# Two expert layers: tiles of 128 tokens with TensorE transposes, against units of 256 tokens with stationary w1 and VectorE's block transpose

## The chip, the cores and the metric

One core of one Trainium2 chip runs the whole kernel. The metric is device time in microseconds: 1581.32 us is the median of three runs of the kernel before (1579.66 to 1583.49). A profile is one further execution, with every instruction and its waits recorded.

## The reference

A linear-attention block over 8 batches of 8 heads (576 tokens, head dimension 64) gives 4608 rows of 512 numbers. Two mixture-of-experts layers of 8 experts follow. Each sends a row to the one expert with the largest gate logit.

```python
def _moe2_ref(x, w_gate, w1, w2):            # the first layer also multiplies by a sigmoid output gate
    logits = x @ w_gate                       # 4608 x 8
    expert_idx = np.argmax(logits, axis=1)
    ...                                       # gate_w: the softmax probability of that expert
    for e in range(E):
        xe = x[expert_idx == e]
        h = np.maximum(xe @ w1[e], 0.0)       # w1: 512 x 1024
        ye = h @ w2[e]                        # w2: 1024 x 512
        out[mask] = gate_w[mask, None] * ye
```

With the reference's inputs (seed 0) the experts get 754, 436, 681, 421, 364, 417, 537 and 998 rows in the first layer, that is 6, 4, 6, 4, 3, 4, 5 and 8 tiles of 128. In the second they get 852, 273, 572, 335, 915, 484, 677 and 500 rows, 7, 3, 5, 3, 8, 4, 6 and 4 tiles. Both layers have 40 tiles.

## The kernel before

Attention runs first, 32 pairs of heads through all engines. The routed rows go to a table in HBM (`routed`), one region an expert, by indirect DMA from GpSimd (POOL). The weights of an expert (w1 and w2, 128 x 8192 numbers, 4 MB) come in four pieces of 1 MB. ScalarE (ACT) writes their rounded part `w_hi` (L499) and VectorE (DVE) the rest `w_lo` (L775), while the expert before is computed. Each fp32 product is made of three matmuls: high by high, high by low, low by high.

The expert layers loop over experts (`expert_loops`, L267) and, inside, over tiles of 128 tokens. For a tile, TensorE (PE) does this (L1135 to L1156):

- `rows_T`, L1083: four transposes of the tile's rows `xs` (one DMA, L360, loaded them) into PSUM. ACT copies them to `xT_hi` (L585), DVE writes `xT_lo` (L887).
- `first_product`, L1108 to L1110: 24 matmuls with a block of xT stationary and 512 columns of w1 moving. The result h has tokens on partitions, so ACT applies relu into `h_sb` (L589).
- `h_T`, L1116: eight transposes of `h_sb` in two groups of four, then ACT (L594) and DVE (L894) write `hT_hi` and `hT_lo`.
- `second_product`, L1126 to L1128: 24 matmuls with hT stationary and 512 columns of w2 moving. DVE scales the result by the gate into `ys` (L917 to L920).

In the first layer a tile also routes the tile before it into the second layer: PE transposes `ys` (L1089), makes logits (L1095) and ranks (L1100); DVE chooses (L860 to L868) and places (L874 to L881); POOL scatters (L400). Order on each engine is the order of the code; semaphores alone tie the engines. After the last tile of the first layer the second layer's plan is made from the counts (`make_plan`, L829), and POOL ends every expert's region with a row block that belongs to nobody (`send_fill`).

Of the kernel before, what the change touches and what calls it, by code (L numbers as in the profile page):

```python
# [33 lines left out]
P = 128  # L34
# [4 lines left out]
def build_program(nc, qk_in, v_in, v_last_in, consts_in, w12, out, B, H, S, D, E):  # L39
# [19 lines left out]
    NOBODY = float(1 << 20)  # L59
    WCOL = w12.shape[1]  # L60
    PIECES = 4
    PC = WCOL // PIECES
# [5 lines left out]
    with ctx:  # L68
# [46 lines left out]
        plan = [sb(f"plan{l}", [1, 3 * E], I32) for l in range(2)]  # L115

        xs = sb("xs", [P, ROW])
        meta = sb("meta", [P, 2])
        meta_next = sb("meta_next", [P, 2])
        ys = sb("ys", [P, ROW])  # L120
        ys_out = sb("ys_out", [P, ROW])
        yT = sb("yT", [P, KT, P])
        id_i = sb("id_i", [P, 1], I32)
        raw = sb("raw", [P, WCOL])
        w_hi, w_lo = [[sb(f"w_{n}0", [P, WCOL], F32R)] for n in ("hi", "lo")]

# [18 lines left out]
        xT_hi, xT_lo = [sb(f"xT_{n}", [P, KT, P], F32R) for n in ("hi", "lo")]  # L145
        h_sb = sb("h_sb", [P, FF])
        hT_hi, hT_lo = [sb(f"hT_{n}", [P, FT, P], F32R) for n in ("hi", "lo")]
        for n, w in (("hi", w_hi), ("lo", w_lo)):
            w.append(sb(f"w_{n}1", [P, WCOL], F32R))

        def w1_of(w):
            return w[:, 0:KT * FF].rearrange("p (k f) -> p k f", f=FF)

# [23 lines left out]
        ps_T = bank(0)  # L177
        ps_H = [bank(1), bank(2)]
        ps_HT = [bank(3), bank(4)]
        ps_Y = bank(5)  # L180
        ps_YT = bank(6)
        ps_L = bank(7, E)
        ps_R = bank(7, 2 * E)
# [44 lines left out]
        s_raw = sem("s_raw")  # L228
# [4 lines left out]
        s_meta = [sem(f"s_meta{l}") for l in range(2)]  # L233
# [4 lines left out]
        s_Hsb = [sem(f"s_Hsb{l}") for l in range(2)]  # L238
        s_HT = [sem(f"s_HT{l}") for l in range(2)]
# [24 lines left out]
        REFILL = 2  # L264
        MADE = 12

        def expert_loops(eng, l, body, start=None, wait=True, end=None):  # L267

            if wait:
                eng.wait_ge(s_plan[l], 1)  # L270
            with eng.Fori(0, E // 2) as pair:
                for par in range(2):
                    n = eng.value_load(plan[l][0:1, bass.ds(pair * 2 + par, 1)], min_val=1, max_val=CAP // P)
                    s0 = eng.value_load(plan[l][0:1, bass.ds(pair * 2 + (par + E), 1)], min_val=0, max_val=CAP // P + E)
                    if start is not None:
                        start(par, pair, s0)
                    with eng.Fori(0, n) as j:
                        body(par, pair, s0 + j, j)
                    if end is not None:
                        end(par, pair, n)  # L280

        def all_tiles(eng, l):

            return eng.value_load(plan[l][0:1, 3 * E - 1:3 * E], min_val=E, max_val=CAP // P + E)
# [7 lines left out]
        def load_piece(eng, c, g):  # L292

            eng.dma_start(raw[:, bass.ds(c * PC, PC)], w12[bass.ds(g * P, P), bass.ds(c * PC, PC)]).then_inc(s_raw, 16)

# [6 lines left out]

        def within(c):

            return nc.s_assert_within(c, 0, PIECES - 1, skip_runtime_bounds_check_because="the branch bounds it")

        @block.sync
        def _(sp):
# [24 lines left out]
            pairs_loaded = 1  # L333
            for c in range(PIECES):
                load_pairs(pairs_loaded, pairs_loaded + 2)
                pairs_loaded += 2
                load_piece(sp, c, 0)
            load_pairs(pairs_loaded, HEADS // 4)

            for c in range(PIECES):  # L340
                sp.wait_ge(s_wlo, c + 1)
                load_piece(sp, c, 1)

            for l in range(2):
                sp.wait_ge(s_plan[l], 1)

                if l == 0:
                    sp.wait_ge(s_sent, 16 * B * RT)
                else:
                    wait_alone(sp, s_sent2, (all_tiles(sp, 0) + 2) * 16)  # L350
                sp.wait_ge(s_fill_first[l], 16)

                def other_fills(par, pair, s0, l=l):
                    if par == 1:
                        sp.wait_ge(s_fill[l], 16 * (E - 1))

                def load_rows(par, pair, s, j, l=l):

                    sp.wait_ge(s_xsfree[l], s + 1)
                    sp.dma_start(xs[:, :], routed[l][bass.ds((pair * 2 + par) * CAP + j * P, P), :]).then_inc(s_xs[l], 16)  # L360
# [3 lines left out]
                n = all_tiles(sp, l)  # L364
                sp.wait_ge(s_xsfree[l], n + 1)
                sp.dma_start(xs[:, :], routed[l][0:P, :]).then_inc(s_xs[l], 16)
                wait_alone(sp, s_xs[l], (n + 1) * 16)
# [3 lines left out]
        def _(pool):  # L371
# [16 lines left out]
            g.memset(ys_out[:, :], 0.0).then_inc(s_fresh, 1)  # L388
            g.memset(ys[:, :], 0.0).then_inc(s_fresh, 1)
            pool.wait_ge(s_fresh, 4)  # L390
            g.memset(nobody_row[:, ID:ID + 1], NOBODY).then_inc(s_made, 1)
            g.memset(ys[:, ID:ID + 1], NOBODY).then_inc(s_made, 1)
# [15 lines left out]
            def split_lo_first(c):  # L408
                pool.wait_ge(s_whi, c + 1)
                cols = slice(c * PC, (c + 1) * PC)  # L410
                g.tensor_tensor(w_lo[0][:, cols], raw[:, cols], w_hi[0][:, cols], ALU.subtract).then_inc(s_wlo, 1)

            with pool.Fori(0, B - 2) as b:
# [19 lines left out]
            def send_next(par, pair, s, j):  # L433
                wait_alone(pool, s_ysout, s + 1)
                wait_alone(pool, s_pos2, s + 1)
                scatter(routed[1], last_row, pos_i[:, 0:1], ys_out[:, :], s_sent2)

            expert_loops(pool, 0, send_next)
            n = all_tiles(pool, 0)
            send_next(0, 0, n, 0)  # L440
            send_fill(1)

            def send_out(par, pair, s, j):
                wait_alone(pool, s_ys[1], s + 1)
                scatter(out, last_token, id_i[:, 0:1], ys[:, 0:DM], s_out)

            expert_loops(pool, 1, send_out)
            n = all_tiles(pool, 1)
            send_out(0, 0, n, 0)
            pool.wait_ge(s_out, n * 16 + 16)  # L450
# [3 lines left out]
        def _(act):  # L454
# [41 lines left out]
            def split_hi(c, g, par):  # L496

                act.wait_ge(s_raw, g * (PIECES * 16) + 2 * PIECES * 16)
                a.activation(w_hi[1 - par][:, bass.ds(c * PC, PC)], raw[:, bass.ds(c * PC, PC)], ACT.Copy).then_inc(s_whi, 1)  # L499

            def split_next(l, par, pair, j):

                g = pair * 2 + (l * E + par)
                with has_next(act, l, par, pair):
                    with act.If(j < PIECES // 2):
                        for h in range(2):
                            split_hi(within(j * 2 + h), g, par)

            def refill(l, par, pair):

                g = pair * 2 + (l * E + par)
                for c in range(PIECES):
                    act.wait_ge(s_wlo, g * PIECES + c + (PIECES + 1))
                    load_piece(act, c, nc.s_assert_within(
                        g + 2, 0, 2 * E - 1, skip_runtime_bounds_check_because="the branch bounds it"))

            def refill_guard(l, pair):

                guard = ExitStack()
                if l == 1:  # L520
                    guard.enter_context(act.If(pair < E // 2 - 1))
                return guard

            def split_rest(l, par, pair, n):

# [686 lines left out]
```

## Time and profile before

| what | us |
|---|---|
| timed runs, median of 3 | 1581.32 |
| profiled execution, own time | 1583.56 |
| its span, first to last instruction | 1581.8 |
| PE busy in the span | 1516.5 (96%) |
| DVE busy | 846.4 (54%) |
| ACT busy | 616.5 (39%) |
| POOL busy | 208.4 (13%) |

The page divides the span into engines, then gives the chain of work that ended last and the costliest groups of instructions. "Busy" of a matmul is its whole passage through the array, and several are in flight together, so the step from one start to the next in the timeline is what a matmul costs in a stream. The bracket behind a row is the time that the engine stood idle before it, and what ended that.

### The profile page before, as it was taken

How to read it: one execution, taken by the hardware profiler on the slowest of the kernel's cores; microseconds unless marked ns; L12 is line 12 of the kernel's file. 1: busy time of each engine (PE TensorE's matmuls, PEld its weight loads, DVE VectorE, ACT ScalarE, POOL GpSimd, SP SyncE). 2: the span in 40 equal slices, each digit the busy share in tenths (PEclk: the TensorE clock that was granted, in tenths of full speed). 3: DMA queues.
4: the chain of work that ended last, by engine and by line, in shares of the span. 5: the costliest groups of instructions: out<-in, count | busy, mean ns of one | idle time of the engine just before them, and what ended most of it. 6: DMA issues, size and time to landing. Idle time of an engine off the chain costs nothing.

```text
span 1581.8 us, 27887 instructions
## 1 busy us (share of the span) xinstructions
PE 1516.5 (96%) x9414; PEld 1325.5 (84%) x9415; DVE 846.4 (54%) x2117; ACT 616.5 (39%) x977; POOL 208.4 (13%) x165
## 2 busy tenths in 40 slices
PE   7999999999994999999999999978999999999996
PEld 7999999999993888888888888866888888888885
DVE  5677777777752646555566646444235345243321
ACT  4445445545541424434344424323234244243321
POOL 0001101100135101101111101012011111011100
PEclk9999999999995999999999999998999999999998
DMA  3323324323324222230333132212313334113110
GB/s 99 103 76 119 121 75 132 97 78 85 106 94 153 107 74 82 95 145 32 147 141 130 54 147 76 100 45 77 153 45 141 146 126 168 47 35 145 47 43 26
DMA packets 79418, 154.60 MB, mean 98 GB/s; under 512 B 40348, under 2 KB 44444, under 8 KB 71200
## 3 DMA queue, kind: packets, MB, share of 16 engines
q1 hardware_dynamic: 60064, 62.03, 13.6%
q10 hardware_dynamic: 8208, 59.00, 9.3%
q0 software_dynamic: 11120, 33.24, 5.4%
q8 instruction: 14, 0.23, 0.1%
q14 instruction: 12, 0.10, 0.0%
HBM read 121.01 MB, written 37.24 MB: 100 GB/s over the span
## 4 chain that ended last, share of the span: by engine, by line
PE 95%; DVE 2%; DMA 1%; issue 1%; POOL 0%; SPq 0%; ACT 0%; DVEq 0%; POOLq 0%; ACTq 0%
PE ps L1026 10%; PE ps L1126 10%; PE ps L1108 9%; PE ps L1110 9%; PE ps L1109 9%; PE ps L1128 9%; PE ps L1127 9%; PE ps L996 7%; PE ps L1116 4%; PE ps L968 3%; PE ps L1083 2%; PE ps L969 2%; PE ps L970 2%; PE ps L1095 2%; PE ps L982 2%; PE ps L1089 1%
## 5 line engine op out<-in xcount | busy, mean ns | idle before, releaser
L589 ACT ACTIVATE h_sb<-ps 128x512 f32<-128x512 f32 x160 | 95.7, 598 | 509.2 <-PE ps L1110 509.2
L1126 PE MATMUL ps<-w_hi,hT_hi 128*128 128x512 f32 x640 | 263.6, 412 | 0.0
L1108 PE MATMUL ps<-w_hi,xT_hi 128*128 128x512 f32 x640 | 259.2, 405 | 3.0 <-DVE xT_lo L887 3.0
L1110 PE MATMUL ps<-w_hi,xT_lo 128*128 128x512 f32 x640 | 252.4, 394 | 0.0
L1109 PE MATMUL ps<-w_lo,xT_hi 128*128 128x512 f32 x640 | 251.3, 393 | 0.0
L1128 PE MATMUL ps<-w_hi,hT_lo 128*128 128x512 f32 x640 | 250.0, 391 | 0.0
L1127 PE MATMUL ps<-w_lo,hT_hi 128*128 128x512 f32 x640 | 249.4, 390 | 0.0
L894 DVE TENSOR_TENSOR hT_lo<-ps,hT_hi 128x512 fp32r<-128x512 f32 x160 | 110.4, 690 | 250.7 <-ACT hT_hi L594 250.7
L1026 PE MATMUL ps<-kv_sb,q_feat 128*128 128x81 f32 (+1 forms) x1280 | 157.5, 276 | 0.8 <-DVE kv_sb L692 0.3
L1026 PEld LDWEIGHTS ps<-kv_sb,q_feat 128*128 128x128 f32 (+1 forms) x1280 | 144.0, 184 | 12.4 <-issue 3.1
L775 DVE TENSOR_TENSOR w_lo<-raw,w_hi x60 | 137.6, 2293 | 31.3 <-ACT w_hi L499 19.6
L1108 PEld LDWEIGHTS ps<-w_hi,xT_hi 128*128 128x128 f32 x640 | 121.6, 190 | 26.4 <-DVE xT_lo L887 3.8
L1110 PEld LDWEIGHTS ps<-w_hi,xT_lo 128*128 128x128 f32 x640 | 121.5, 190 | 26.3
L1128 PEld LDWEIGHTS ps<-w_hi,hT_lo 128*128 128x128 f32 x640 | 120.1, 188 | 26.3
L1109 PEld LDWEIGHTS ps<-w_lo,xT_hi 128*128 128x128 f32 x640 | 121.9, 190 | 22.9
L594 ACT ACTIVATE hT_hi<-ps 128x512 fp32r<-128x512 f32 x160 | 95.6, 597 | 116.3 <-PE ps L1116 116.3
L1127 PEld LDWEIGHTS ps<-w_lo,hT_hi 128*128 128x128 f32 x640 | 120.8, 189 | 19.6
L1126 PEld LDWEIGHTS ps<-w_hi,hT_hi 128*128 128x128 f32 x640 | 120.4, 188 | 19.1
L400 POOL DMA_INDIRECT routed<-ys_out,pos_i x41 | 65.5, 1598 | 493.5 <-DVE pos_i L881 493.5
L400 POOL DMA_INDIRECT out<-ys,id_i x41 | 65.5, 1598 | 431.7 <-DVE ys L920 419.1
L996 PE MATMUL ps<-vv,k_feat 128*128 128x65 f32 x1024 | 121.5, 272 | 0.0
L996 PEld LDWEIGHTS ps<-vv,k_feat 128*128 128x128 f32 x1024 | 119.7, 192 | 0.0
(150 smaller groups left out, 2287.9 us busy)
## 6 DMA issues: line engine op xcount, KB each, us to landing
raw<-w ACTq DMA_DIRECT2D x56, 1024.0 KB, 8.3
xs<-routed SPq DMA_DIRECT2D x82, 264.0 KB, 2.7
qk<-qk_in SPq DMA_DIRECT2D x64, 320.0 KB, 4.0
vv<-v_in SPq DMA_DIRECT2D x32, 256.0 KB, 3.3
raw<-w SPq DMA_DIRECT2D x8, 1024.0 KB, 6.0
v_last<-v_last_in SPq DMA_DIRECT2D x32, 64.0 KB, 2.8
routed<-ys_out,pos_i POOLq DMA_INDIRECT x41, 4.2
out<-ys,id_i POOLq DMA_INDIRECT x41, 3.9
```

Source lines behind the costliest of these rows:

```text
L400: g.indirect_dma_start(dst, bass.IndirectOffsetOnAxis(index, 0), src, None, bounds_check=last, oob_is_err=False).then_inc(done, 16)
L589: a.activation(h_sb[:, half * BANK:(half + 1) * BANK], ps_H[half], ACT.Relu).then_inc(s_Hsb[l], 1)
L775: v_.tensor_tensor(w_lo[1 - par][:, cols], raw[:, cols], w_hi[1 - par][:, cols], ALU.subtract).then_inc(s_wlo, 1)
L894: v_.tensor_tensor(x, ps_HT[half], hi, ALU.subtract).then_inc(s_HTlo[l], 1)
L996: last = t_.matmul(ps_kv[:, half, hh * VW:(hh + 1) * VW], k_feat[:, half, 2 * t + hh, :], vv[:, par, (hh * FULL + t) * VW + hh:(hh * FULL ...
L1026: last = t_.matmul(o, q_t, kv_rows[:, half, hh * KW:(hh + 1) * KW], start=(half == 0), stop=(half == 1))
L1108: t_.matmul(ps_H[half], xT_hi[:, k, :], hi[:, k, cols], start=(k == 0), stop=False)
L1109: t_.matmul(ps_H[half], xT_hi[:, k, :], lo[:, k, cols], start=False, stop=False)
L1110: last = t_.matmul(ps_H[half], xT_lo[:, k, :], hi[:, k, cols], start=False, stop=(k == KT - 1))
L1126: t_.matmul(ps_Y, hT_hi[:, f, :], hi[:, f, :], start=(f == 0), stop=False)
L1127: t_.matmul(ps_Y, hT_hi[:, f, :], lo[:, f, :], start=False, stop=False)
L1128: last = t_.matmul(ps_Y, hT_lo[:, f, :], hi[:, f, :], start=False, stop=(f == FT - 1))
```

## The change

- **Units.** The loop takes 256 tokens (a unit of width 2) at a time. An expert with an odd number of tiles ends with a unit of 128 tokens (width 1, the new `If`). An expert counts for at least two tiles. That makes 19 double and 2 single units in the first layer, 18 and 4 in the second.
- **First product.** A block of w1 (128 x 128) is stationary and 256 tokens of xT move (128 in a single unit): 96 matmuls a unit. The result is already hT, so `h_T` and the relu copy go. ACT applies relu into `hT_hi` and DVE computes max(h, 0) minus `hT_hi`. Three PSUM banks take the four quarters in turn.
- **Rows.** They come in five DMAs, four column quarters of 32 partitions each and the two bookkeeping columns. DVE transposes 32 x 32 blocks, two instructions of 128 x 512 a unit. Rows of w1 are permuted on the host to fit. PE's `rows_T` goes.
- **Weights.** Raw weights share their bytes with `w_lo`, two sets. SP issues the pieces of expert g+1 from the first unit of expert g, after waits for that memory. All four pieces are split in an expert's first unit. The second expert's weights are loaded at the start of each layer.
- **Second product and routing** take the two halves of a unit in turn, with a PSUM bank each. Routing works on two tiles at once.
- During attention, SP writes a nobody block into each region's second tile (16 DMAs).

```diff
-                    n = eng.value_load(plan[l][0:1, bass.ds(pair * 2 + par, 1)], min_val=1, max_val=CAP // P)
-                    s0 = eng.value_load(plan[l][0:1, bass.ds(pair * 2 + (par + E), 1)], min_val=0, max_val=CAP // P + E)
+                    n = eng.value_load(plan[l][0:1, bass.ds(pair * 2 + par, 1)], min_val=1, max_val=CAP // (2 * P))
+                    u0 = eng.value_load(plan[l][0:1, bass.ds(pair * 2 + (par + E), 1)], min_val=0, max_val=UNITS)
+                    odd = eng.value_load(plan[l][0:1, bass.ds(pair * 2 + (par + 3 * E), 1)], min_val=0, max_val=1)
                     if start is not None:
-                        start(par, pair, s0)
+                        start(par, pair, u0)
                     with eng.Fori(0, n) as j:
-                        body(par, pair, s0 + j, j)
+                        body(2, par, pair, u0 + j, j, u0)
+                    with eng.If(odd > 0):
+                        body(1, par, pair, u0 + n, n, u0)
...
+            sp.wait_ge(s_made, MADE)
+            for l in range(2):
+                for e in range(E):
+                    sp.dma_start(routed[l][e * CAP + P:e * CAP + 2 * P, :], nobody_row[:, :]).then_inc(s_pre[l], 16)
+                load_pairs(pairs_loaded, pairs_loaded + 1)
+                pairs_loaded += 1
...
+            sp.wait_ge(s_lgsb, B)
+            sp.wait_ge(s_xold, B)
             for c in range(PIECES):
-                sp.wait_ge(s_wlo, c + 1)
-                load_piece(sp, c, 1)
+                load_piece(sp, c, 1, 1)
+
+            def load_blocks(row, w, l):
+                sp.dma_start(xs_meta[:, 0:w, :], routed[l][bass.ds(row, w * P), ID:SC + 1].rearrange("(t p) d -> p t d", p=P)).then_inc(s_xs[l], 16)
+                for q in range(NQ):
+                    sp.dma_start(xs[q * Q:(q + 1) * Q, 0:w * NQ, :],
+                                 routed[l][bass.ds(row, w * P), q * P:(q + 1) * P].rearrange("(a t) d -> t a d", t=Q)).then_inc(s_xs[l], 16)
...
+                    n = all_units(sp, 0)
+                    wait_alone(sp, s_Y[0], n * 2)
+                    sp.wait_ge(s_wlo, (E + 1) * PIECES)
+                    for c in range(PIECES):
+                        load_piece(sp, c, E + 1, 1)
+                    wait_alone(sp, s_sent2, n * 32 + 48)
...
+                def load_rows(w, par, pair, u, j, u0, l=l):
+
+                    sp.wait_ge(s_xsfree[l], u + 1)
+                    load_blocks((pair * 2 + par) * CAP + j * (2 * P), w, l)
+                    if w == 2:
+                        with sp.If(j < 1):
+                            refill(par, pair, u0, l)
...
+                        wait_alone(sp, s_wlo, g * PIECES + PIECES // 2)
+                        wait_alone(sp, s_H[l], u0 * 4)
+                        for c in range(PIECES // 2):
+                            load_piece(sp, c, nxt, 1 - par)
+                        wait_alone(sp, s_wlo, g * PIECES + PIECES)
+                        wait_alone(sp, s_Y[l], u0 * 2)
+                        for c in range(PIECES // 2, PIECES):
...
+                def xT_hi_part(u, t, l=l):
+                    act.wait_ge(s_T[l], u * 2 + (t + 1))
+                    a.activation(x_block(xT_hi, t), xs_block(t), ACT.Copy).then_inc(s_Thi[l], 1)
+
+                def hT_hi_part(u, q, w, l=l):
+                    act.wait_ge(s_H[l], u * 4 + (q + 1))
+                    a.activation(hT_hi[:, 2 * q:2 * q + 2, 0:w * P],
+                                 h_block(q, w), ACT.Relu).then_inc(s_HThi[l], 1)
...
+                def xT_lo_part(u, t, l=l):
+                    dve.wait_ge(s_Thi[l], u * 2 + (t + 1))
+                    v_.tensor_tensor(x_block(xT_lo, t), xs_block(t), x_block(xT_hi, t),
+                                     ALU.subtract).then_inc(s_Tlo[l], 1)
+
+                def rows_T(u, t, l=l):
+                    if t == 0:
+                        dve.wait_ge(s_xs[l], (u + 1) * (XS_DMAS * 16))
+                    half = slice(t * NQ, (t + 1) * NQ)
+                    v_.transpose(xs_t[:, half, :].rearrange("p a d -> p (a d)"),
+                                 xs[:, half, :].rearrange("p a d -> p (a d)")).then_inc(s_T[l], 1)
+
+                def hT_lo_part(u, q, w, l=l):
+                    dve.wait_ge(s_HThi[l], u * 4 + (q + 1))
+                    v_.scalar_tensor_tensor(hT_lo[:, 2 * q:2 * q + 2, 0:w * P], h_block(q, w), 0.0,
+                                            hT_hi[:, 2 * q:2 * q + 2, 0:w * P], ALU.max, ALU.subtract).then_inc(s_HTlo[l], 1)
...
+                    hT_lo_part(u, 0, w)
+                    hT_lo_part(u, 1, w)
+                    split_next(w, l, par, pair, j, 0)
+                    hT_lo_part(u, 2, w)
                     if l == 0:
+                        take_logits(u)
+                        choose_next(u)
+                    split_next(w, l, par, pair, j, 1)
+                    hT_lo_part(u, 3, w)
+                    rows_T(u + 1, 0)
+                    rows_T(u + 1, 1)
+                    split_next(w, l, par, pair, j, 2)
+                    xT_lo_part(u + 1, 0)
                     if l == 0:
+                        route_b_next(u)
+                    evict(u, 0, w)
+                    xT_lo_part(u + 1, 1)
+                    split_next(w, l, par, pair, j, 3)
+                    evict(u, 1, w)
+                    dve.wait_ge(s_ys[l], u * 2 + 4)
+                    take_meta(u + 1)
...
+                    if q == 0:
+                        pe.wait_ge(s_Tlo[l], u * 2 + 2)
+                    elif q == 3:
+                        pe.wait_ge(s_HTlo[l], u * 4 + 1)
+                    for f in (2 * q, 2 * q + 1):
+                        o = h_block(q, w)[:, f % 2, :]
+                        cols = slice(f * P, (f + 1) * P)
+                        for k in range(KT):
+                            t_.matmul(o, hi[:, k, cols], xT_hi[:, k, 0:w * P], start=(k == 0), stop=False)
+                            t_.matmul(o, lo[:, k, cols], xT_hi[:, k, 0:w * P], start=False, stop=False)
+                            last = t_.matmul(o, hi[:, k, cols], xT_lo[:, k, 0:w * P], start=False, stop=(k == KT - 1))
+                    last.then_inc(s_H[l], 1)
...
+                    first_product(u, 0, w, par)
                     if l == 0:
+                        next_T(u, 0)
+                    first_product(u, 1, w, par)
                     if l == 0:
+                        next_T(u, 1)
+                    first_product(u, 2, w, par)
+                    if l == 0:
+                        next_logits(u)
+                    first_product(u, 3, w, par)
+                    second_product(u, 0, w, par, range(0, FT // 2))
+                    if l == 0:
+                        next_ranks(u)
+                    second_product(u, 0, w, par, range(FT // 2, FT))
+                    if w == 2:
+                        second_product(u, 1, w, par, range(0, FT))
...
```

PE in the second layer before, in the second half of a tile (`ps` is PSUM, `h_sb` the relu result, `xs` the rows):

```order
L1110 MATMUL ps<-w_hi,xT_lo 128x512
L1081 ISA
L1083 MATMUL ps<-ident,xs 128x128 x4
L1126 MATMUL ps<-w_hi,hT_hi 128x512
L1127 MATMUL ps<-w_lo,hT_hi 128x512
L1128 MATMUL ps<-w_hi,hT_lo 128x512
L1114 REGISTER_ALU
L1116 MATMUL ps<-ident,h_sb 128x128 x4
L1126 MATMUL ps<-w_hi,hT_hi 128x512
```

The same engine now, where the first product of a unit of 256 ends in the first layer and the second begins:

```order
L1164 MATMUL ps<-xT_hi,w_hi 128x256
L1165 MATMUL ps<-xT_hi,w_lo 128x256
L1166 MATMUL ps<-xT_lo,w_hi 128x256
L1178 MATMUL ps<-w_hi,hT_hi 128x512
L1179 MATMUL ps<-w_lo,hT_hi 128x512
L1180 MATMUL ps<-w_hi,hT_lo 128x512
```

The transposes of `xs` and `h_sb` between the products are gone, and w1 matmuls are half as wide.

DVE at the end of a single unit in the first layer now (`xT_lo` belongs to the unit that follows, `s_Y0` counts finished second products):

```order
L919 CAST pos_i<-pos 128x2 [waits s_link]
L945 COPY ys<-meta 128x1 [waits s_ysout,s_xsfree0]
L947 MEMSET ys 128x1
L952 ISA
L954 TENSOR_SCALAR ys<-ps,meta 128x512 [waits s_Y0]
L922 REGISTER_ALU
L923 TENSOR_TENSOR xT_lo<-xs_t,xT_hi 128x4x128 [waits s_Thi0]
L952 REGISTER_ALU
L956 MEMSET away 128x1 [waits s_Y0]
```

And before, in a tile of the first layer, where the next tile's `xT_lo` stands right behind `hT_lo`, some twenty rows ahead of the wait for the second product (`s_Y0`):

```order
L890 REGISTER_ALU
L894 TENSOR_TENSOR hT_lo<-ps,hT_hi 128x512 [waits s_HThi0]
L884 REGISTER_ALU
L887 TENSOR_TENSOR xT_lo<-ps,xT_hi 128x512 [waits s_Thi0]
L904 REGISTER_ALU [waits s_meta0]
L854 COPY meta_next<-xs 128x2 [waits s_xs0]
```

The second half of `xT_lo` has moved behind the wait for the second product's first half.

## Rows read from the trace of the kernel before

**Rows 1.** The chain of work that ended last, by engine

```profile
PE 95%; DVE 2%; DMA 1%; issue 1%; POOL 0%; SPq 0%; ACT 0%; DVEq 0%; POOLq 0%; ACTq 0%
```

**Rows 2.** Two windows: length, engines' busy us, PE clock, DMA share, GB/s

```profile
560.00:800.00 240.00, 240.00 (x1296) 202.03 (x1294) 133.37 (x464) 93.77 (x152) 28.77 (x18) 1.00 0.25 91
1300.00:1560.00 260.00, 260.00 (x1272) 215.71 (x1271) 94.47 (x180) 82.92 (x118) 32.35 (x22) 1.00 0.23 84
```

**Rows 3.** PE's transposes by line: busy us, mean ns, idle before, releaser

```profile
L1116 PE MATMUL ps<-ident,h_sb 128*128 128x128 f32 x640 | 95.8, 272 | 0.0
L1083 PE MATMUL ps<-ident,xs 128*128 128x128 f32 x328 | 51.6, 280 | 28.9 <-DMA xs<-routed 28.9
```

**Rows 4.** Timeline of PE, second layer: start us, duration us, engine, line, operation

```profile
1200.35 0.39 PE L1108 MATMUL ps<-w_hi,xT_hi 128*128 128x512 f32 x1
...
1204.20 0.39 PE L1110 MATMUL ps<-w_hi,xT_lo 128*128 128x512 f32 x1
1204.43 0.60 PE L1116 MATMUL ps<-ident,h_sb 128*128 128x128 f32 x4
...
1216.71 0.60 PE L1116 MATMUL ps<-ident,h_sb 128*128 128x128 f32 x4
```

**Rows 5.** Timeline of PE in attention, its projections

```profile
305.22 0.28 PE L969 MATMUL ps<-w_phi_lo,qk_hi 128*128 128x256 f32 x1
...
306.42 0.28 PE L970 MATMUL ps<-w_phi_hi,qk_lo 128*128 128x256 f32 x1
...
306.60 0.28 PE L969 MATMUL ps<-w_phi_lo,qk_hi 128*128 128x128 f32 x1
...
306.82 1.06 PE L982 MATMUL ps<-ident,shift 128*128 128x128 f32 x8
```

**Rows 6.** Timeline of PE, last tile of the first layer

```profile
1041.56 0.39 PE L1108 MATMUL ps<-w_hi,xT_hi 128*128 128x512 f32 x1
...
1047.91 0.95 PE L1095 MATMUL ps<-consts,yT 128*128 128x8 f32 x8
1048.72 0.64 PE L1083 MATMUL ps<-ident,xs 128*128 128x128 f32 x4
...
1055.03 0.39 PE L1128 MATMUL ps<-w_hi,hT_lo 128*128 128x512 f32 x1
```

**Rows 7.** Timeline of DVE in the same tile

```profile
1048.90 0.17 DVE L860 COPY lg<-ps 128x8 f32<-128x8 f32 x1 [1.29 <-PE ps L1095]
...
1050.69 0.69 DVE L894 TENSOR_TENSOR hT_lo<-ps,hT_hi 128x512 fp32r<-128x512 f32 x1
1051.29 0.68 DVE L887 TENSOR_TENSOR xT_lo<-ps,xT_hi 128x512 fp32r<-128x512 f32 x1
...
1051.95 0.16 DVE L874 TENSOR_REDUCE esum<-expd 128x1 f32<-128x8 f32 x1
...
1053.62 0.15 DVE L881 CAST pos_i<-pos 128x1 int32<-128x1 f32 x1
```

**Rows 8.** PE's next row after that tile, and what it waited for

```profile
1056.38 0.66 PE L1089 MATMUL ps<-ident,ys 128*128 128x128 f32 x4 [0.96 <-DVE ys L920]
```

**Rows 9.** The low part of a weight piece on DVE, by line

```profile
L775 DVE TENSOR_TENSOR w_lo<-raw,w_hi x60 | 137.6, 2293 | 31.3 <-ACT w_hi L499 19.6
```

**Rows 10.** The high part on ACT: min, median, max ns

```profile
L499 ACT ACTIVATE w_hi<-raw x64: 1898/1907/1920, 430.1 to 1468.1; - x60, 128x2048 fp32r<-128x2048 f32 x4
```

**Rows 11.** Loads of xs: issue on SP in ns, landing in us

```profile
L360 SPq DMA_DIRECT2D xs<-routed x80: 332/333/353, 499.0 to 1540.0; - x80
...
DMA to landing us min/median/max: 2.6/2.7/8.2
```

**Rows 12.** Loads of a weight piece (tile raw)

```profile
DMA to landing us min/median/max: 4.6/7.3/11.9
```

**Rows 13.** Loads of v in attention: count, KB each, us to landing

```profile
vv<-v_in SPq DMA_DIRECT2D x32, 256.0 KB, 3.3
```

**Rows 14.** Timeline of POOL at the change of layers, one scatter

```profile
1064.38 0.98 POOL L400 DMA_INDIRECT routed<-nobody_row,fill_i  x1 [0.30 <-DVE plan L841]
```

More of the change, by code:

```diff
@@ L496, in split_hi, with split_next @@
             def split_hi(c, g, par):
[L498 to L524, printed above, removed]
-                g = pair * 2 + (l * E + par)
-                with has_next(act, l, par, pair):
-                    with act.If(n < PIECES // 2):
-                        with act.Fori(n * 2, PIECES) as c:
-                            split_hi(within(c), g, par)
-                with refill_guard(l, pair):
-                    with act.If(n < REFILL + 1):
-                        refill(l, par, pair)
+                act.wait_ge(s_raw[c], g * 16 + 32)
+                cols = slice(c * PC, (c + 1) * PC)
+                a.activation(w_hi[1 - par][:, cols], w_raw[1 - par][:, cols], ACT.Copy).then_inc(s_whi, 1)
+            def split_next(w, l, par, pair, j, c):
+                if w == 2:
+                    with act.If(j < 1):
+                        with has_next(act, l, par, pair):
+                            split_hi(c, pair * 2 + (l * E + par), par)
             def gate_exp(b):
@@ L1128, in second_product @@
-                        last = t_.matmul(ps_Y, hT_lo[:, f, :], hi[:, f, :], start=False, stop=(f == FT - 1))
-                    return last
-                def new_expert(par, pair, s0, l=l):
-                    wait_alone(pe, s_wlo, pair * (2 * PIECES) + (l * E + par + 1) * PIECES)
-                def tile(par, pair, s, j, l=l):
-                    pe.wait_ge(s_Tlo[l], s + 1)
-                    first_product(0, par, range(KT)).then_inc(s_H[l], 1)
-                    first_product(1, par, range(KT // 2))
-                    h_T(0, s)
+                        if t == 0 and f % 2 == 0:
+                            pe.wait_ge(s_HTlo[l], u * 4 + (f // 2 + 1))
@@ new lines, in second_product, with new_expert @@
+                        t_.matmul(ps_Y[t], hT_hi[:, f, rows], hi[:, f, :], start=(f == 0), stop=False)
+                        t_.matmul(ps_Y[t], hT_hi[:, f, rows], lo[:, f, :], start=False, stop=False)
+                        last = t_.matmul(ps_Y[t], hT_lo[:, f, rows], hi[:, f, :], start=False, stop=(f == FT - 1))
+                    if fs[-1] == FT - 1:
+                        last.then_inc(s_Y[l], 3 - w)
+                def new_expert(par, pair, u0, l=l):
+                    wait_alone(pe, s_wlo, pair * (2 * PIECES) + (l * E + par + 1) * PIECES)
```

446 lines of the change are left out of this document (209 added, 237 removed).

## Prediction, made before the changed kernel ran

> **What bounds the kernel now.** Read the chain of waits first: 95% of it is PE [rows 1]. Then the windows: in the middle of either expert layer PE is busy in every microsecond, at a granted clock of 1.00, while DVE is busy for 133 of 240 us and 94 of 260 us [rows 2]. So in both layers time changes by what PE has to issue, and by any gap that a late operand opens. The third view is the groups by line, for the transposes: 640 of `h_sb` (8 for each of 80 tiles) and 328 of the rows, which also carry 28.9 us of waiting for loads where the two layers start [rows 3]. The timeline then gives steps from start to start; the mean length in the groups (272 ns for a transpose) is no price, because matmuls overlap.
>
> **Steps of PE.** Seventeen steps of a 512-column matmul take 1204.20 - 1200.35 = 3.85 us, 0.2265 us each [rows 4]. A tile of the second layer lasts 1216.71 - 1204.43 = 12.28 us [rows 4]; its 48 matmuls take 10.87, which leaves 1.41 for three groups of four transposes, 0.47 each. In attention the same kind of matmul runs with 256 moving columns: ten steps take 306.42 - 305.22 = 1.20 us, 0.120 each. With 128 columns two steps take 306.82 - 306.60 = 0.22, 0.110 each, hardly less [rows 5]. Halving the columns from 512 thus costs 2 x 0.120 - 0.2265 = 13.5 ns a pair, and a matmul of 128 columns costs twice what its columns would. A tile of the first layer lasts from 1041.56 to 1055.03 + 0.23, 13.70 us [rows 6]; the 1.42 us over the second layer are routing, 0.81 of it logits (1047.91 to 1048.72).
>
> The Trainium skill (TensorE: Matmul & The Clock Gate, section Back-to-back issue gap) gives 262 cycles for 256 columns and 518 for 512. By that, halving costs 6 cycles or 2.5 ns, an estimate from the page, and the forecast below would be some 20 us lower. The attention rows show 13.5 ns and decide here; the page's value is a rival.
>
> **Double units, 37 of them.** The first product is 96 x 0.120 = 11.52 us, the second 48 x 0.2265 = 10.87, together 22.39. Two tiles took 24.56. Gain 2.17 us: six transpose groups go (2.82), the narrower matmuls give back 0.65. In the first layer routing of two tiles stays at about 2.84, so the difference is the same. 37 x 2.17 = 80.3 us gained.
>
> **Single units, 6 of them.** 96 matmuls of 128 columns take 96 x 0.110 = 10.56 us where 24 matmuls of 512 took 5.44; the second product is 5.44. In the second layer that is 16.00 against 12.28, 3.72 lost; in the first layer routing runs for two halves though one is empty, 18.84 against 13.70, 5.14 lost. A wait is added too. `xT_lo` of the next unit's second half stands on DVE behind the scaling of this unit's first half, which waits for the second product. In a double unit PE has another 5.4 us of work meanwhile; in a single one it has none. The nearest row is the end of the first layer, where PE also waits for the second product and its scaling: last matmul over at 1055.26, next start at 1056.38, 1.12 us [rows 8]. Add one subtraction of 128x512, 0.60 from start to start (1050.69 to 1051.29, [rows 7]): 1.7 us. Loss: 4 x 5.4 + 2 x 6.8 = 35.3 us.
>
> **First units of experts, where DVE is fullest.** All four weight pieces are split in one unit. Each takes ACT 1.9 us and DVE 2.3 [rows 9, 10]. I follow DVE in a first-layer unit from PE's first matmul. Two quarters and one transpose group end at 6.2; ACT's relu, a copy and the split of piece 0 end at 9.5; DVE's split of piece 0 ends at 11.9 and the third `hT_lo` at 12.5. Choosing takes 1050.69 - 1048.90 = 1.8 [rows 7], to 14.4; then split 1 (16.8), the fourth `hT_lo` (17.4, wanted by PE at about 18.4), two block transposes (18.6), split 2 (21.0), the first `xT_lo` (21.6), placing, 1.8 by [rows 7] (23.5), scaling (24.2), the second `xT_lo` (24.9). PE asks for it at 22.39 + 2.84 = 25.2. That is a tie, and I book 0.5 us for each of eight such units: 4 us. In the second layer there is no routing and the same chain ends near 20.3 against 22.4: nothing.
>
> The block transpose has no row in this trace. Below, it might run as fast as the 0.60 of a 128x512 subtraction [rows 7], or a little faster; above, I take twice that, since it reads and writes in another pattern, and the same for the subtraction from SBUF with its 32-column runs. I take 0.60, its nearest row.
>
> **Rows in five loads.** Before, one load of 264 KB lands 2.7 us after issue, and an issue takes 0.33 [rows 11]. Now five go out, the last 1.3 us after the first. A load of v moves 256 KB in 256-byte runs in 3.3 us [rows 13], the nearest to 512-byte runs. So all have landed after about 4.7 us, against 2.7; 2.7 is the bound below, five in series, 13.5, the bound above. Inside a layer this lies beside PE: a unit's rows are asked for at the start of the unit before and needed 13 us later or more. In a first unit SP issues the refill's last two pieces ahead, some 6 us of traffic by half of the longest landing of a piece, 11.9 [rows 12]; the rows then land near 13 after the unit's start and are used at 14.6 or 17.4. Where a layer starts nothing hides the load: 2 x 1.9 = 3.8 us. The rest of that chain (block transposes, ACT, DVE, against PE transposes, ACT, DVE) I take as equal.
>
> **The change of layers.** Behind the last unit stand one more transpose group (0.47) and four more logit matmuls (0.81), two linked steps of the plan (0.4), one more scatter on POOL (0.98 + 0.30, [rows 14]) ahead of the fills that SP waits for, and four weight pieces on SP's queue that share the DMA engines with the scatters: 1.5, between 0 and 4. Together 4.5 us.
>
> **At no cost:** the removed copies on ACT and DVE (neither bounds); the 16 nobody blocks written in attention, because q, k and v are loaded a pair of heads ahead (uncovered, sixteen loads of 2.7 would be 43 us); the waits on SP inside the refill, which are over when its loop reaches the next rows; the memory now shared by raw weights and `w_lo`.
>
> **Sum.** -80.3 + 35.3 + 4.0 + 3.8 + 4.5 = -32.7 us against the profiled execution's 1583.56, its span of 1581.8 and the 1.8 around it: 1550.9. That execution was 2.2 us above the median of the runs, so 1549 is what I expect of a median.
>
> **Rivals.**
>
> 1. Late DVE. Block transposes and SBUF subtractions at 1.2 us instead of 0.6 put 2.4 us on the chain of a first unit: 19 us in the first layer, 2 in the second, 0.6 in each of six single units, 1.8 at each layer start, 28 us in all: 1577. For it: the tie above. Against: every 128x512 step of DVE seen takes 0.6 to 0.75.
> 2. Halving the columns costs nearly nothing, as the page has it: 37 x 96 x 5.5 ns = 19.5 us less, 1529. Against: 0.120 repeats through the attention phase in the very shape.
> 3. Slower: the five loads land one after the other, 13.5 us after the first issue. The layer starts lose 2 x 8.8 more. In a first unit the rows land at 2 + 6 + 13.5 = 21.5: about 3.3 us more than booked in eight first-layer units and 4.8 in seven of the second layer. Sum 78, 1627. It decides from about 10.9 us, where the gain is gone. For it: loads of xs of up to 8.2 us have been seen [rows 11]. Against: v's 256 KB in 3.3 us [rows 13].
>
> The rule beside the last one is the Trainium skill's (DMA: Bandwidth & Descriptors, Rules for kernel authors): transfers to disjoint groups of partitions run on the same DMA engines and serialise, so one transfer of 128 partitions is to be preferred. No row here shows quarters.
>
> **How the numbers follow.** Forecast 0.60, with a range of its own from 1540 to 1561; late DVE 0.14; cheap halves 0.08; serial loads 0.12; a mix of late DVE and late loads that just eats the gain 0.06. The range 1528 to 1578 takes in the first three. What a measurement can tell from no change is 0.2%, 3.2 us: faster 0.82, within it 0.06, slower 0.12.
>
> **What would show it.** In the new trace: steps of 0.120 in w1 matmuls with 256 columns and 0.110 with 128; double units of 22.4 us in the second layer and near 25.2 in the first; a gap of about 1.7 us behind each of six single units and none of more than 1 us elsewhere within a layer; block transposes of 0.6 us; last row loads 5 us after the first issue. Steps above 0.128 us (32.7 us spread over 4128 matmuls is 8 ns each) would undo the gain, and gaps at every unit would mean that DVE or the loads have become the bound.

## The result and the profile after

The changed kernel takes 1572.47 us (median of 4 runs, 1571.24 to 1573.10) against 1580.82 us for the kernel before (1579.66 to 1583.49): a ratio of 0.9944, 95% interval 0.9927 to 0.9961. It is faster by 8.35 us. The forecast was about 32 us of the median (1549), 32.7 of the profiled execution; the two profiled spans differ by 11.3 us (1581.8 and 1570.5). The time lies outside the band of the likeliest case (1540 to 1561). It lies inside the wide range (1528 to 1578) only by luck, since that range reaches so far up for late DVE, which did not occur. Three quarters of the expected gain are missing, and the trace shows where they went.

The chain of waits by engine, which answers to [rows 1], and two windows inside the layers (the columns of [rows 2]):

```profile
PE 93%; DVE 2%; DMA 2%; issue 1%; SPq 1%; POOL 0%; ACT 0%; DVEq 0%; POOLq 0%; ACTq 0%
```

```profile
620.00:790.00 170.00, 170.00 (x1167) 155.76 (x1167) 90.16 (x220) 60.66 (x82) 14.39 (x12) 1.00 0.34 111
1350.00:1550.00 200.00, 200.00 (x1289) 183.06 (x1288) 80.65 (x125) 47.00 (x62) 21.23 (x18) 1.00 0.28 87
```

PE still ends the program and is full wherever double units follow one another. Its share of the chain fell by two points, and DMA and SP's issues gained them: the loss is in places where PE stands still. PE's timeline confirms the steps, in answer to [rows 4, 5, 6]:

```profile
692.36 0.28 PE L1164 MATMUL ps<-xT_hi,w_hi 128*128 128x256 f32 x1
...
717.64 0.28 PE L1164 MATMUL ps<-xT_hi,w_hi 128*128 128x256 f32 x1
...
815.58 0.39 PE L1180 MATMUL ps<-w_hi,hT_lo 128*128 128x512 f32 x1
817.41 0.38 PE L1164 MATMUL ps<-xT_hi,w_hi 128*128 128x256 f32 x1 [1.44 <-DVE xT_lo L923]
...
1153.01 0.28 PE L1164 MATMUL ps<-xT_hi,w_hi 128*128 128x128 f32 x1
...
1154.13 0.28 PE L1165 MATMUL ps<-xT_hi,w_lo 128*128 128x128 f32 x1
...
1377.34 0.28 PE L1164 MATMUL ps<-xT_hi,w_hi 128*128 128x256 f32 x1
...
1379.13 0.28 PE L1164 MATMUL ps<-xT_hi,w_hi 128*128 128x256 f32 x1
...
1380.33 0.28 PE L1165 MATMUL ps<-xT_hi,w_lo 128*128 128x256 f32 x1
...
1399.76 0.28 PE L1164 MATMUL ps<-xT_hi,w_hi 128*128 128x256 f32 x1
```

Ten steps take 1.20 us with 256 columns and 1.12 with 128. A double unit lasts 717.64 - 692.36 = 25.28 us in the first layer and 1399.76 - 1377.34 = 22.42 in the second (forecast 25.2 and 22.39). Behind a single unit PE idles 1.44 us, as foreseen.

What PE waited for from the first expert unit on (us in total, times, longest), and the block transposes on DVE (duration in ns, min/median/max):

```profile
PE ps L1164 <- DVE xT_lo L923: 64.6, 8, 28.5
PE ps L1164 <- issue: 2.8, 1, 2.8
```

```profile
L930 DVE STREAM_TRANSPOSE xs_t<-xs x90: 667/686/711, 507.8 to 1548.0; 128x512 f32<-128x512 f32 x90
```

The eight waits are the two layer starts and six single units. Before, the starts cost 28.9 us of waiting for rows [rows 3] and 3.0 for `xT_lo`; now they make up 56.0 of the 64.6. The wait called "issue" stands ahead of the fourth unit alone. A block transpose costs what a subtraction of the same size does (median 0.686 us against 0.682 for `xT_lo`), and two of them take 1.30 us back to back: no late DVE.

### The profile page after: what moved, and what is told of

It reads as the page before. It is cut to its first block, busy times and chain, and to the rows that moved or that the text cites. A ratio compares the mean times of both kernels' runs of the same rounds, so it can differ in the third digit from the quotient of the medians.

```text
span 1570.5 us, 29990 instructions
## 1 busy us (share of the span) xinstructions
PE 1469.3 (94%) x10718; PEld 1367.0 (87%) x10719; DVE 833.3 (53%) x1714; ACT 537.1 (34%) x802; POOL 189.6 (12%) x173
## 4 chain that ended last, share of the span: by engine, by line
PE 93%; DVE 2%; DMA 2%; issue 1%; SPq 1%; POOL 0%; ACT 0%; DVEq 0%; POOLq 0%; ACTq 0%
PE ps L1164 11%; PE ps L1166 11%; PE ps L1165 11%; PE ps L1076 10%; PE ps L1178 10%; PE ps L1179 9%; PE ps L1180 9%; PE ps L1046 7%; PE ps L1018 3%; PE ps L1142 2%; PE ps L1019 2%; PE ps L1020 2%; PE ps L1032 2%; PE ps L1135 1%; PE ps L1062 1%
## 5 line engine op out<-in xcount | busy, mean ns | idle before, releaser
L1164 PE MATMUL ps<-xT_hi,w_hi 128*128 128x256 f32 (+1 forms) x1376 | 396.4, 288 | 67.4 <-DVE xT_lo L923 64.6
L1166 PE MATMUL ps<-xT_lo,w_hi 128*128 128x256 f32 (+1 forms) x1376 | 391.0, 284 | 0.0
L1165 PE MATMUL ps<-xT_hi,w_lo 128*128 128x256 f32 (+1 forms) x1376 | 390.8, 284 | 0.0
L1164 PEld LDWEIGHTS ps<-xT_hi,w_hi 128*128 128x128 f32 x1376 | 266.8, 194 | 72.5 <-DVE xT_lo L923 67.3
L625 ACT ACTIVATE hT_hi<-ps 128x512 fp32r<-128x512 f32 (+1 forms) x172 | 97.7, 568 | 649.1 <-PE ps L1166 649.1
L935 DVE SCALAR_TENSOR_TENSOR hT_lo<-ps,hT_hi 128x512 fp32r<-128x512 f32 (+1 forms) x172 | 112.3, 653 | 346.6 <-ACT hT_hi L625 346.6
L1165 PEld LDWEIGHTS ps<-xT_hi,w_lo 128*128 128x128 f32 x1376 | 267.0, 194 | 1.2
L1166 PEld LDWEIGHTS ps<-xT_lo,w_hi 128*128 128x128 f32 x1376 | 266.7, 194 | 0.0
L809 DVE TENSOR_TENSOR w_lo<-w_raw,w_hi 128x2048 fp32r<-128x2048 f32 x60 | 136.8, 2279 | 20.5 <-ACT w_hi L562 20.5
L562 ACT ACTIVATE w_hi<-w_raw 128x2048 fp32r<-128x2048 f32 x64 | 122.1, 1907 | 0.0
```

The source lines that it names most:

```text
L562: a.activation(w_hi[1 - par][:, cols], w_raw[1 - par][:, cols], ACT.Copy).then_inc(s_whi, 1)
L625: a.activation(hT_hi[:, 2 * q:2 * q + 2, 0:w * P], h_block(q, w), ACT.Relu).then_inc(s_HThi[l], 1)
L809: v_.tensor_tensor(w_lo[1 - par][:, cols], w_raw[1 - par][:, cols], w_hi[1 - par][:, cols], ALU.subtract).then_inc(s_wlo, 1)
L935: v_.scalar_tensor_tensor(hT_lo[:, 2 * q:2 * q + 2, 0:w * P], h_block(q, w), 0.0, hT_hi[:, 2 * q:2 * q + 2, 0:w * P], ALU.max, ALU.subtrac ...
L1164: t_.matmul(o, hi[:, k, cols], xT_hi[:, k, 0:w * P], start=(k == 0), stop=False)
L1165: t_.matmul(o, lo[:, k, cols], xT_hi[:, k, 0:w * P], start=False, stop=False)
```

## Where the gain went, stage by stage

**The change of layers** lasts from the end of the last second product to the next first product: 1079.19 - 1043.89 = 35.30 us, before 1074.75 - 1055.43 = 19.32. The pieces of the chain of waits there (start us, us, what), after:

```profile
1043.89 0.45 PE ps L1135 x4
...
1055.38 7.94 DMA routed<-nobody_row,fill_i
1063.50 0.28 SPq L291
...
1066.23 0.39 SPq L369
...
1068.50 7.84 DMA xs<-routed
1076.37 0.72 DVE xs_t L930
...
1079.19 0.58 PE ps L1164
```

and before:

```profile
1055.19 0.24 PE ps L1128
...
1064.38 2.74 DMA routed<-nobody_row,fill_i
1067.31 0.55 SPq L273
...
1069.23 2.88 DMA xs<-routed
1072.16 1.13 PE ps L1083 x4
...
1074.75 0.79 PE ps L1108
```

Routing and the second scatter take 11.49 us up to the first fill, before 8.95: 2.5 more, near the forecast's 2.96. But the fill lands after 7.94 us, not 2.74, and the rows 7.84 us behind the last of their issues, not 2.88. SP's own part between the two (three plan values read, not two; five issues, not one) is 5.2 us against 2.1. The queues show what is in the way. SP's timeline and, for 1043 to 1080 us, the busy tenths of the DMA engines in 40 slices:

```profile
1055.05 2.22 SPq L313 DMA_DIRECT2D w_raw<-w  x4
1066.23 0.39 SPq L369 DMA_DIRECT2D xs_meta<-routed  x1
```

```profile
DMA  0000000000007399999999999999999999600000
```

Four weight pieces, 4 MB, leave 0.3 us ahead of the fill, and the DMA engines are full until about 2 us before the last rows have come. SP stands in `sp.wait_ge(s_plan[l], 1)` before it issues them, although memory for them was free 11 us earlier.

**The start of the first layer** has the same pattern: the first fill takes 6.64 us to land and not 2.74, behind weights issued at 482.13; SP's part is 5.6 us against 2.5. From the first rank product to the first expert product it is 28.1 us, before 21.0. The chain there, after:

```profile
492.61 6.64 DMA routed<-nobody_row,fill_i
...
504.81 2.94 DMA xs<-routed
...
510.58 0.58 PE ps L1164
```

and before:

```profile
493.73 2.74 DMA routed<-nobody_row,fill_i
...
498.96 2.99 DMA xs<-routed
...
504.58 0.79 PE ps L1108
```

**Two single units of the first layer** take 23.9 us each, the wait of 1.44 behind them included. Windows of one of them (length, engines' busy us, PE clock, DMA share, GB/s):

```profile
793.50:802.30 8.80, 8.80 (x82) 8.80 (x80) 2.52 (x5) 1.97 (x4) 1.69 (x1) 1.00 0.37 100
802.30:804.10 1.80, 1.80 (x19) 1.80 (x18) 0.42 (x1) 1.33 (x2) 0.00 (x0) 1.00 0.00 0
804.10:811.20 7.10, 7.10 (x31) 6.67 (x32) 3.14 (x13) 0.92 (x3) 0.00 (x0) 0.52 0.10 20
1148.70:1166.00 17.30, 16.39 (x121) 15.04 (x119) 5.54 (x15) 2.76 (x6) 0.97 (x1) 1.00 0.47 161
```

PE is busy without a gap, but behind 8.8 us of mostly 128-column products and 1.8 us of logits (16 matmuls of 8 columns) the granted clock falls from 2.4 to 1.2 GHz for 7 us. At a granted clock of 0.52, these 7.10 us cost the unit 3.4 us. The last row is a single unit of the second layer, which has no routing: its clock stays, and it takes 17.82 us, wait included.

## Experiments

All times are medians beside runs of the kernel before on the same chip (1581.25 us with the first four kernels, 1579.93 with the next four). "Changed" stands for 1572.47.

**1. Weights ahead of the plan wait**, at the change of layers alone:

```diff
             for l in range(2):
-                sp.wait_ge(s_plan[l], 1)
                 if l == 0:
+                    sp.wait_ge(s_plan[l], 1)
...
                         load_piece(sp, c, E + 1, 1)
+                    sp.wait_ge(s_plan[l], 1)
```

> One edit to the changed kernel: at the change of layers SyncE waits for the second plan behind the issue of the four weight pieces, not ahead of it, so that they leave at about 1044 us of the profile and not at 1055. Theory (the 4 MB of weights share the DMA engines with the first fill and the first row loads): the fill lands in about 4 us instead of 7.9, the rows in 3 to 4 instead of 7.8, TensorE's stretch without expert work shrinks from 35.3 to about 27 us, time about 1565. Rival (the five row loads are slow by themselves, behind eight fills): stretch 34 to 36 us, time 1571 to 1574.

Measured 1565.05 us, 0.9899 (0.9885 to 0.9912) of before. The chain there:

```profile
1056.06 2.75 DMA routed<-nobody_row,fill_i
...
1063.82 4.70 DMA xs<-routed
1068.54 0.72 DVE xs_t L930
```

The fill is back at 2.75 us and the stretch at 27.85. The weights were the fill's whole delay and 3.1 of the 5.0 us that the rows had lost. What remains over the 19.32 of before is the longer routing, SP's part (5.0 us against 2.1) and rows that still land 1.8 us later. The Trainium skill (DMA: Bandwidth & Descriptors, Rules for kernel authors) says that loads of all issuers run on the same 16 DMA engines and interleave; this pair of runs agrees, with 7.94 and 2.75 us for one and the same fill.

**2. Weights behind the first rows**, at the start of the first layer: the four `load_piece(sp, c, 1, 1)` move from ahead of the loop into the first unit's `load_rows`, behind `load_blocks`.

> One edit to the changed kernel: at the start of the first layer the four weight pieces of the second expert are issued behind the first unit's row loads and not 20 us ahead of them. Theory (the weights delay the token scatters, the first fill and the rows): first fill lands in about 5 us instead of 9.4, the time from the last rank product to the first expert product falls from 28.2 to about 22.5 us, time about 1567. Rival (five loads cost it): still 27 to 28 us, time 1571 to 1574. If the pieces now come too late for their split, the second unit gets a stall and the time is above 1574.

Measured 1571.93 us, 0.9938 (0.9926 to 0.9950): no gain clear of the scatter. The time is in the rival's band, the mechanism is nearer the theory's, and neither side holds whole. The fill lands in 2.81 us (6.64 in the changed kernel by the chain above, not the 9.4 of the expectation), but the rows 4.41 us behind their last issue, where it was 2.94. The weights that now leave right behind them explain little of that: number 8 leaves them there, holds seven fills back and has 3.24. The stretch is 25.6 us instead of 28.1. In this profile the first unit took 1.1 us longer than in the changed kernel, the fourth 1.5 and the change of layers 1.2: what was gained did not reach the end.

**3. Wide products in single units** of the first layer, the second half of the columns over stale rows (the same for all four quarters; ACT and DVE read the result bank to match):

```diff
-                    first_product(u, 0, w, par)
+                    wf = 2 if l == 0 else w
+                    first_product(u, 0, wf, par)
...
```

> One edit to the changed kernel: the two single units of the first layer run their first product over 256 columns (half of them stale rows that nobody reads), the second product stays as it is. Theory (TensorE's granted clock falls to 1.2 GHz behind the narrow 128-column products): the clock stays at 1.00, each of the two units takes about 21.4 us instead of 23.9, time about 1567.5. Rival (the eight-column logits alone bring the clock down): clock 0.5 for some 7 us as before, units 24.5 us, time about 1574.

Measured 1564.54 us, 0.9908 (0.9894 to 0.9923). One such unit in two windows:

```profile
789.00:798.00 9.00, 9.00 (x69) 8.61 (x69) 4.31 (x7) 1.44 (x4) 3.30 (x2) 1.00 0.37 97
798.00:806.00 8.00, 8.00 (x68) 7.87 (x67) 2.54 (x13) 2.35 (x5) 0.00 (x0) 1.00 0.00 0
```

The clock holds and the unit takes 21.44 us. Here logits alone did not bring the clock down, nor did narrow products without them (second layer): where it fell, both had run. The two units explain 4.9 us of the 7.9 (the five runs lie between 1564.30 and 1568.93). The rest lies ahead of the edited code and is not the edit's: this profile's first expert product came 4.7 us earlier. There the last 40 attention products ran at 2.4 GHz (4.8 us for 8.8), SP issued the weights at 477.17 and not at 482.13, and the first fill, behind most of them, landed in 3.01 us.

**4. Split before the emptying** in single units:

```diff
+                    if w == 1:
+                        xT_lo_part(u + 1, 1)
                     evict(u, 0, w)
-                    xT_lo_part(u + 1, 1)
+                    if w == 2:
+                        xT_lo_part(u + 1, 1)
```

> One edit to the changed kernel: in single units VectorE splits the second half of the next rows before it empties the result bank, not behind it. Theory: TensorE's six waits of 1.44 us behind single units go, 8.6 us in all, time about 1564. Rival (another wait is hardly earlier, ScalarE's half of that split or the emptied bank): under 3 us gained, time 1570 to 1573.

Measured 1564.16 us, 0.9892 (0.9878 to 0.9905). All six waits are gone; a single unit takes 16.22 us in the second layer (17.82) and 22.28 in the first (23.9), 9.6 us in all.

**5. Five loads in the kernel before** (waits for rows count to 80, not 16). Its quarters are 128 rows by 128 columns, 64 KB each; those of the changed kernel lie on 32 partitions and have 128 KB:

```diff
-    sp.dma_start(xs[:, :], routed[l][bass.ds((pair * 2 + par) * CAP + j * P, P), :]).then_inc(s_xs[l], 16)
+    sp.dma_start(xs[:, ID:SC + 1], routed[l][rows, ID:SC + 1]).then_inc(s_xs[l], 16)
+    for q in range(4):
+        sp.dma_start(xs[:, q * P:(q + 1) * P], routed[l][rows, q * P:(q + 1) * P]).then_inc(s_xs[l], 16)
```

> One edit to the kernel before: each tile's 128 rows come in five loads (two columns of row data, then four column quarters) and no longer in one; the rows still lie row by row and TensorE still transposes them. Theory (the five loads alone, issued one behind the other, bring the rows some 3.7 us later at each of the two layer starts): time about 1588.5. The forecast's term (1.9 us at each start): about 1585. Rival (what the rows lost in the changed kernel was contention with weights alone): 1581 to 1582.

Measured 1646.99 us, 1.0420 (1.0406 to 1.0435): every expected time missed. The two layer starts do what the forecast's term said: PE's waits for rows there grow from 17.7 to 20.0 us and from 11.2 to 13.2. The other 63 us come from 14 tiles inside the layers, one for each refill of weights. In the first layer (PE's waits; then DMA queues and issues around one of them, KB each and us to landing; then the window behind it):

```profile
PE ps L1089 <- DMA xs<-routed: 15.4, 8, 2.1
```

```profile
q10 hardware_dynamic: 564, 4.10, 59.5%
...
xs<-routed SPq DMA_DIRECT2D x4, 64.0 KB, 10.3
```

```profile
557.80:561.50 3.70, 3.68 (x14) 3.31 (x15) 1.04 (x2) 1.81 (x4) 0.00 (x0) 0.59 0.00 0
```

While 4 MB of weights pass, quarters of 64 KB land after 10.3 us, within 1.6 us of one another. PE waits 2 us, and the clock that falls at the end of that wait makes a tile 3.6 us longer in all. In the second layer the quarters are issued 0.5 us apart and land about 3 us apart; the four of one tile (from 1141 us on):

```profile
DMA to landing us min/median/max: 4.6/8.7/11.9
```

There PE waits 3.8 us and a tile is 5.7 longer. So the late rows of rival 3 exist, in the second layer one behind the other as it has them (the last 14.0 us behind the first issue, where it had 13.5), and tiles of 12 to 14 us show them. In the changed kernel the quarters of an expert's first unit land together, 4.9 to 7.7 us after issue, and a unit of 22 to 25 us hides them: PE waits for none.

**6. Rows by TensorE again**, w1 still stationary under 256 tokens: one load of whole rows, transposes into the free PSUM bank, no block transpose.

```diff
+                def rows_T(u, t, l=l):
...
+                    for k in range(KT):
+                        last = t_.transpose(ps_T[:, k * P:(k + 1) * P], xs[:, t, k * P:(k + 1) * P], ident[:, :])
...
                     first_product(u, 3, w, par)
+                    rows_T(u + 1, 0)
```

> The changed kernel with one of its two parts undone: rows come in one load of whole rows and TensorE transposes them (two batches of four in each unit, into the free bank, the second behind the first half's split), w1 stays stationary under 256 tokens. Theory (the block transposes take 8 steps of about 0.117 us per unit off TensorE and cost at the layer starts): 42 units times 0.94 = 39 us back, 5 to 8 us of waits in single units, 2 to 4 us less at each layer start, time 1600 to 1615, so that this part alone makes the kernel slower than before. Rival (TensorE's transposes were nearly free and the gain is the stationary weights alone): 1570 to 1585.

Measured 1620.13 us, 1.0242 (1.0223 to 1.0260), 5 us beyond the theory's band. Double units take 26.25 and 23.37 us, 0.96 more each: 35.5 us over 37. PE also stands still for 2.3 us ahead of the fourth unit and 2.8 ahead of the sixth (see number 9). One piece of its chain at the change of layers:

```profile
1094.60 7.91 DMA xs<-routed
```

One load of 528 KB beside the four weight pieces lands 7.91 us after its issue; five landed 7.84 us behind the last issue and 10.1 behind the first. So the number of loads costs about the 2 us that run 5 shows, and is not the main thing that makes the rows late there. The two starts are no shorter (29.6 and 36.3 us), since two batches through one bank take 5.4 us up to the first product (1102.64 to 1108.06) and the block transposes with their splits 2.8. With TensorE's transposes, loaded and ordered like this, stationary weights are a loss.

**7 and 8. The mended kernel.** Number 7 has edits 1, 3 and 4. Number 8 adds edit 2 and holds seven fills back:

```diff
                             s_fill[l] if e else s_fill_first[l])
+                    if e == 0:
+                        pool.wait_ge(s_xs[l], XS_DMAS * 16)
```

> The changed kernel with three edits together: weight pieces ahead of the plan wait at the change of layers, wide first products in the first layer's single units, split ahead of the emptying in single units. Theory (three separate losses, which add up): 1572.5 - 7.4 - 5 - 8.4 = about 1551.5. Rival (they hide one another): 1556 or more.

> The kernel with the three edits, and two more at the layer starts: the second expert's first weights behind the first row loads, and seven of the eight fill scatters of each layer behind the landing of the first rows. Theory (the seven fills share the DMA engines with the five loads): rows land about 4.5 us behind their first issue instead of 6.6 to 6.9 at both starts, time about 1545.5. Rival (the five loads' own issue and landing make up the time): rows still 6.3 us or more, time 1549 to 1551.5.

Number 7 took 1549.82 us, 0.9808 (0.9794 to 0.9821): the losses are separate and add up. Number 8 took 1544.40 us, 0.9767 (0.9752 to 0.9783), the fastest here. Its rows land 3.24 and 3.05 us behind the last issue, 5.4 and 5.2 behind the first: the theory had 4.5, the rival 6.3 or more, and the time is the theory's. Against the 4.41 of number 2 and the 4.70 and 4.02 of numbers 1 and 7, the seven fills were worth 1.0 to 1.7 us at each start. The four quarters do not land one after the other here.

**9. One body on TensorE.** Number 8, with no branch past a single unit's body in PE's program:

```diff
...
+                        with eng.Fori(0, n) as j:
+                            body(2, par, pair, u0 + j, j, u0)
+                return
```

Here `n` counts single units as well.

> The kernel with the three edits and the two at the layer starts, where TensorE's program now has one body for each parity of the expert: it runs single units as double ones (half of the work on stale rows that nobody reads) and has no branch past a single unit's body; the other engines keep both bodies. Theory (the 2.3 to 2.8 us of 'issue' ahead of the fourth unit come with the first jump past a body that has not run yet): no such wait on TensorE; the time itself rises by 4 x 6.2 + 2 x 5.4 us less 2.6, to about 1577. Rival (the wait belongs to the turn from the first expert to the second): the wait of 2.3 us or more is still there.

One run: 1575.35 us (expected about 1577), where the kernel before took 1579.54. PE's longest waits from 470 us on:

```profile
PE ps L1181 <- DVE xT_lo L937: 41.8, 2, 23.7
PE ps L1104 <- DVE onehot L784: 4.8, 1, 4.8
PE ps L1164 <- DVE onehot L920: 2.0, 1, 2.0
```

The "issue" wait, 2.3 to 2.8 us ahead of the fourth unit in the profiles of the changed kernel and of runs 1 to 4 and 6 to 8, is gone, and that unit takes 25.29 us. So the wait goes with the second body and the branch past it; the turn to the second expert alone does not bring it. In runs 2, 3 and 6 to 8 the clock was also low behind it, for 1.5 us more. In each of these waits the instruction queue brings one packet of 16 KB, which takes 0.9 to 1.3 us. In the wait of the changed kernel (588.2 to 591 us):

```profile
q8 instruction: 1, 0.02, 2.4%
```

Run 6 has a second such wait, ahead of its sixth unit, and a second packet in it. That PE waits for these instructions is likely, but no run separates the packet from the jump.

## Why the prediction failed, point by point

- **Double units:** right. 24.55 - 22.42 = 2.13 and 27.39 - 25.28 = 2.11 us a unit, 78.4 in all for 80.3. The Trainium skill's 262 cycles for 256 columns (TensorE: Matmul & The Clock Gate, section Back-to-back issue gap) would be 0.109 us at 2.4 GHz, an estimate from the page. The steps here take 0.120 at a granted clock of 1.00, and the measurement decides: rival 2 did not occur.
- **Single units:** 42.6 us for 35.3. The second layer's were right (5.5 each for 5.4, its wait included). The first layer's lost 10.2 each for 6.8, because the term "routing runs for two halves" priced the unit at full clock, 3.4 us short each. That lower clock was in no term and no rival.
- **DVE in first units:** 0 for the 4.0 booked. In the fourth unit the last `xT_lo` ended 24.0 us after PE's start where I had 24.9, ahead of PE's demand 25.4 us after its start. Rival 1 did not occur.
- **Start of the first layer:** 7.1 us for 1.9, in which the weights ahead of the first fill had no term at all. The five loads by themselves are worth 2.0 to 2.2 (run 5).
- **Change of layers:** 16.0 us for 6.4 (1.9 + 4.5). This is the step that failed most. I booked 1.5 us, at most 4, for weights that share the DMA engines with the scatters, and nothing for rows that share them too. Run 1 prices the weights at 7.5 (35.30 - 27.85): the fill 5.2, the rows 3.1, less 0.9 of small changes elsewhere. The wait for the plan, ahead of those loads in SP's code, would have shown that they leave together with the fills. Most of the rest is SP's part between the fill and the last row load (3.1 us more than before, of which I had booked 1.3) and the seven other fills beside the rows (1.0 to 1.7 by run 8).
- **Not foreseen:** the 2.8 us jump, and 1.9 us gained because the first unit of each layer loses less to the low clock than the first tile did (1.7 and 2.3 us over a later one, before 2.9 each).

Sum: -78.4 + 42.6 + 7.1 + 16.0 + 2.8 - 1.9 = -11.8 us, against 11.3 between the spans. The near match hides two small terms: the changed kernel is 1.1 us ahead at the first rank product (482.5 against 483.6), and about 1.6 us go in places that I don't list, such as 0.1 us in each unit behind a single one. The likeliest case's mechanism stood in double units. Side terms took 24.4 us more than booked: the two starts 14.8, the clock in single units 6.8, the jump 2.8. Three edits of code order and width bring the time to 1549.82, beside the 1549 of the forecast by chance, since its sum is another than mine.

## What to carry to other kernels

Where a stage starts cold, list what every queue issues between the last wait and the first operand, and read in the code which wait each bulk load stands behind: a load that costs nothing beside compute can delay a transfer that nothing hides, here by 7.5 us in one start. Price a rarely run shape (a remainder unit) with its own clock, not with that of the main shape; padding it to the main shape can be cheaper (21.44 us for 23.9 here). A reordering that halves a steady-state term should be checked first at its seams, which here cost more than a quarter of what the steady state gave.

## What was not expected of the hardware

- TensorE dropped to 1.2 GHz for 7 us with no idle time in its rows, behind 8.8 us of mostly 128-column products and 1.8 us of 8-column logits. With 256 columns in the same unit it stayed at 2.4 GHz (run 3).
- In run 5's first layer, seven waits of 1.7 to 2.1 us for rows were each followed by a stretch at 1.2 GHz (granted clock 0.59 in the window shown). An eighth, of 1.89 us, was not, nor were the six of 1.44 us behind single units.
- A first jump past a body of code that had not run went with a wait of TensorE of 2.3 to 2.8 us and one 16 KB instruction load in it.
- An indirect fill of 264 KB landed in 2.74 us before the change and in 7.94 us beside 4 MB of weights.
